# Two-layer MLP after attention: reciprocals into a PSUM bank of their own, weight splits spread over more steps, some low parts on GpSimd

### Which function is being tuned?

```python
# attn_out as x: 1536 tokens x 512; w_in 512 x 2048; w_out 2048 x 512
def _moe_ref(x, w_in, w_out):                     # layer 0
    h = x @ w_in
    sp = np.where(h > 20.0, h, np.log1p(np.exp(np.minimum(h, 20.0))))
    return (h * np.tanh(sp)) @ w_out

def _moe2_ref(x, w_in, w_out, a, b):              # layer 1
    h = x @ w_in
    h2 = h * h
    P = a[0] + a[1] * h + a[2] * h2 + a[3] * h2 * h
    Q = 1.0 + np.abs(b[0]) * np.abs(h) + np.abs(b[1]) * h2
    return (P / (Q + 1e-06)) @ w_out
```

### What was edited?

The reciprocal of both layers is written to bank 2 instead of over its operand in SBUF, and the multiply that follows reads it there. Hidden tiles rotate through three banks; the list `HID` names the bank of each tile of a chunk. Waits for a free bank use the distance to the last tile in the same bank (4, 3 or 2). Weight splits are spaced 5/4 steps instead of 1 in the first stage and 8/5 instead of 3/2 in the second. For the weight tiles 6 and up whose number leaves 1 when divided by 4, the low part of `w_out` is made by GpSimd and counted on a semaphore of its own.

```diff
+HID = (0, 1, 2) * 4 + (0, 1, 2, 1)
...
-        hid = [bank[i] for i in (7, 0, 1, 2)]
+        hid = [bank[i] for i in (7, 0, 1)]
+        inverse = bank[2][:, 0:HALF]
...
-        first_splits = {W_FROM + i: WRES + i for i in range(FT - WRES)}
-        second_splits = {LAG + 1 + i * 3 // 2: FT + i for i in range(FT)}
+        first_splits = {W_FROM + i * 5 // 4: WRES + i for i in range(FT - WRES)}
+        second_splits = {LAG + 1 + i * 8 // 5: FT + i for i in range(FT)}
+        def on_pool(w):
+            return isinstance(w, int) and w >= WRES and w % 4 == 1
+        def lows_of_out(w):
+            if not isinstance(w, int):
+                return w + 1, 0
+            there = sum(on_pool(j) for j in range(w + 1))
+            return w + 1 - there, there
+        def hid_gap(f):
+            return next(d for d in range(1, FT) if HID[f - d] == HID[f])
...
@@ TensorE, hidden
-                if layer == 0 and opening(c) and 0 < f < 4:
-                    pe.wait_ge(mx_ok, HEADS * QT - 1 + f // 3)
+                if layer == 0 and opening(c) and 0 < f < 3:
+                    pe.wait_ge(ex_ok, HEADS * QT - 1)
...
-                if layer == 1 and not (opening(c) and f < 4):
-                    pe.wait_ge(th_ok, n - TILES - 3)
-                elif layer == 1 or not (opening(c) and f < 4):
-                    pe.wait_ge(h_cp, n - 3)
-                z = hid[f % 4][:, 0:HALF]
+                gap = hid_gap(f)
+                if layer == 1 and not (opening(c) and f < gap):
+                    pe.wait_ge(th_ok, n - TILES - gap + 1)
+                elif layer == 1 or not (opening(c) and f < 3):
+                    pe.wait_ge(h_cp, n - gap + 1)
+                z = hid[HID[f]][:, 0:HALF]
@@ TensorE, output (the same in the weight loads and before the last reads)
-                pe.wait_ge(wo_lo, w + 1)
+                here, there = lows_of_out(w)
+                pe.wait_ge(wo_lo, here)
+                if there > 0:
+                    pe.wait_ge(wp_lo, there)
@@ VectorE, first_layer
+                if opening(c) and f == 0:
+                    dve.wait_ge(ex_ok, HEADS * QT)
                 dve.wait_ge(d_ok, n + 1)
-                nc.vector.reciprocal(t_d[:, j, :], t_d[:, j, :]).then_inc(rc_ok, 1)
+                if not (opening(c) and f == 0):
+                    dve.wait_ge(g_ok, n)
+                nc.vector.reciprocal(inverse, t_d[:, j, :]).then_inc(rc_ok, 1)
                 dve.wait_ge(rc_ok, n + 1)
                 dve.wait_ge(hu_ok, n + 1)
-                tt(t_g[:, j, :], t_g[:, j, :], t_d[:, j, :], ALU.mult).then_inc(g_ok, 1)
+                tt(t_g[:, j, :], t_g[:, j, :], inverse, ALU.mult).then_inc(g_ok, 1)
@@ VectorE, second_layer: the same, with
+                dve.wait_ge(g_ok, TILES + n)
@@ VectorE, step
-                if w is not None:
+                if w is not None and not on_pool(w):
@@ GpSimd, step, behind the low part of w_in
+                    if on_pool(w):
+                        pool.wait_ge(w_hi, 2 * w + 2)
+                        tt(w_tile(w % FT, 3), w_raw[:, w_slot(w)[0], 1, :], w_tile(w % FT, 2).bitcast(F32),
+                           ALU.subtract).then_inc(wp_lo, 1)
```

More of the change, by code:

```diff
@@ L160, in build @@
         w_hi = sem("w_hi")
-        wi_lo, wo_lo = sem("wi_lo"), sem("wo_lo")
+        wi_lo, wo_lo, wp_lo = sem("wi_lo"), sem("wo_lo"), sem("wp_lo")
         g1_ok, g2_ok = sem("g1_ok"), sem("g2_ok")
@@ L337, in load_w @@
                     wait(w_hi, 2 * free)
-                    sp.wait_ge(wo_lo, free)
+                    here, there = lows_of_out(free - 1)
+                    sp.wait_ge(wo_lo, here)
+                    if there > 0:
+                        sp.wait_ge(wp_lo, there)
                 sp.dma_start(w_raw[:, slot, 1, :], w_out[layer][:, f, :]).then_inc(wo_ld[slot], 16)
@@ L630, in copy_hidden @@
                     act.wait_ge(hu_ok, n - 1)
-                fn(t_h[:, j, :], hid[f % 4][:, 0:HALF], ACT.Copy).then_inc(h_cp, 1)
+                fn(t_h[:, j, :], hid[HID[f]][:, 0:HALF], ACT.Copy).then_inc(h_cp, 1)
             def first_front(c, f):
@@ L654, in second_layer @@
                 n, j = number(0, c, f), f % 2
-                x = hid[f % 4][:, 0:HALF]
+                x = hid[HID[f]][:, 0:HALF]
                 act.wait_ge(g1_ok, TILES + n + 1)
@@ L710, in chunk_before @@
                         act.wait_ge(wi_lo, 2 * FT)
-                        act.wait_ge(wo_lo, 2 * FT)
+                        here, there = lows_of_out(2 * FT - 1)
+                        act.wait_ge(wo_lo, here)
+                        act.wait_ge(wp_lo, there)
                     read_sums(b[0], b[1])
@@ L836, in clamp @@
                     dve.wait_ge(u_ok, n - 1)
-                nc.vector.tensor_scalar(t_e[:, j, :], hid[f % 4][:, 0:HALF], 20.0, None, ALU.min).then_inc(min_ok, 1)
+                nc.vector.tensor_scalar(t_e[:, j, :], hid[HID[f]][:, 0:HALF], 20.0, None, ALU.min).then_inc(min_ok, 1)
             def first_layer(c, f):
@@ L853, in second_layer @@
                 dve.wait_ge(poly_ok, 4 * n + 4)
-                tt(t_g[:, j, :], hid[f % 4][:, 0:HALF], t_g[:, j, :], ALU.mult).then_inc(th_ok, 1)
+                tt(t_g[:, j, :], hid[HID[f]][:, 0:HALF], t_g[:, j, :], ALU.mult).then_inc(th_ok, 1)
                 dve.wait_ge(dd_ok, n + 1)
-                nc.vector.reciprocal(t_d[:, j, :], t_d[:, j, :]).then_inc(rc_ok, 1)
+                dve.wait_ge(g_ok, TILES + n)
+                nc.vector.reciprocal(inverse, t_d[:, j, :]).then_inc(rc_ok, 1)
                 dve.wait_ge(rc_ok, TILES + n + 1)
                 dve.wait_ge(pp_ok, n + 1)
-                tt(t_g[:, j, :], t_g[:, j, :], t_d[:, j, :], ALU.mult).then_inc(g_ok, 1)
+                tt(t_g[:, j, :], t_g[:, j, :], inverse, ALU.mult).then_inc(g_ok, 1)
             def step(layer, c, f, w):
```

### What did one profiled run look like?

One profiled execution on the slowest core, in us unless ns is written; L12 is line 12 of the kernel. 1 busy time (PEld: TensorE's weight loads), 2 busy tenths in 40 slices (PEclk: granted clock), 3 DMA queues, 4 the chain that ended last, 5 costly groups with the idle time before them and its releaser, 6 DMA issues.

```text
span 837.3 us, 14860 instructions
## 1 busy us (share of the span) xinstructions
PE 778.6 (93%) x4368; PEld 727.2 (87%) x4368; DVE 748.8 (89%) x903; ACT 617.4 (74%) x1249; POOL 576.3 (69%) x552
## 2 busy tenths in 40 slices
PE   2799999999999899999999999998899999999997
PEld 1688888888888898999999999997788999999995
DVE  2688888988988799999889879999999999998996
ACT  1588788788788577777667666789778778777775
POOL 3325535545521699999879879998987777776775
PEclk9999999999999999999999999999999999999999
DMA  7545465465450033100000001222201001000001
GB/s 188 129 104 147 101 157 145 100 158 147 104 139 1 1 113 107 34 2 1 0 0 0 1 1 51 76 76 76 77 1 39 1 1 38 0 0 29 9 0 38
DMA packets 35929, 50.00 MB, mean 60 GB/s; under 512 B 4144, under 2 KB 20656, under 8 KB 35888
## 3 DMA queue, kind: packets, MB, share of 16 engines
q1 hardware_dynamic: 35888, 49.50, 22.6%
HBM read 26.29 MB, written 3.15 MB: 35 GB/s over the span
## 4 chain that ended last, share of the span: by engine, by line
PE 55%; POOL 16%; DVE 16%; issue 5%; SPq 3%; ACT 2%; DMA 2%; DVEq 0%; POOLq 0%; ACTq 0%
DVE t_d L856 7%; PE ps_o L445 7%; PE ps_t L431 6%; PE bank L505 6%; PE bank L504 6%; PE bank L503 6%; PE ps_s L416 6%; POOL t_g L971 4%; POOL t_u L968 3%; POOL g_lo L988 3%; PE bank L530 3%; PE bank L532 3%; PE bank L531 3%; PE bank L538 3%; PE bank L540 3%
## 5 line engine op out<-in xcount | busy, mean ns | idle before, releaser
L988 POOL TENSOR_TENSOR g_lo<-t_g,g_hi 128x384 fp32r<-128x384 f32 x128 | 132.1, 1032 | 71.8 <-ACT g_hi L672 71.8
L846 DVE RECIPROCAL t_d<-t_d 128x384 f32<-128x384 f32 x64 | 162.6, 2541 | 6.5 <-ACT t_d L651 6.4
L856 DVE RECIPROCAL t_d<-t_d 128x384 f32<-128x384 f32 x64 | 162.4, 2538 | 1.3 <-POOL t_d L980 1.3
L752 DVE TENSOR_SCALAR_CACHE_REDUCE prob<-ps_s 128x768 f32<-128x768 f32 x96 | 91.4, 953 | 39.2 <-PE ps_s L416 39.0
L577 ACT ACTIVATE pt_hi<-ps_t 128x384 fp32r<-128x384 f32 x192 | 85.7, 489 | 42.4 <-PE ps_t L431 40.5
L505 PE MATMUL bank<-x_hi,w_b 128*128 (+1 forms) x320 | 107.9, 337 | 0.0
L504 PE MATMUL bank<-x_lo,w_b 128*128 (+1 forms) x320 | 107.9, 337 | 0.0
L503 PE MATMUL bank<-x_hi,w_b 128*128 (+1 forms) x320 | 107.8, 337 | 0.0
L672 ACT ACTIVATE g_hi<-t_g 128x384 fp32r<-128x384 f32 x128 | 66.8, 522 | 55.3 <-DVE t_g L859 53.0
L568 ACT ACTIVATE prob<-prob,nmax 128x768 f32<-128x768 f32 x96 | 89.9, 936 | 19.6 <-DVE prob L752 19.6
L766 DVE TENSOR_TENSOR pt_lo<-ps_t,pt_hi 128x384 fp32r<-128x384 f32 x192 | 97.5, 548 | 3.3 <-ACT pt_hi L577 2.5
(11 more groups left out here) (121 smaller groups left out, 2237.9 us busy)
## 6 DMA issues: line engine op xcount, KB each, us to landing
w_raw<-moe_w_in_dram SPq DMA_DIRECT2D x32, 256.0 KB, 2.8
w_raw<-moe_w_out_dram SPq DMA_DIRECT2D x32, 256.0 KB, 2.7
q_raw<-q_dram SPq DMA_DIRECT2D x8, 384.0 KB, 4.4
k_raw<-k_dram SPq DMA_DIRECT2D x8, 384.0 KB, 5.0
v_raw<-v_dram SPq DMA_DIRECT2D x8, 384.0 KB, 3.2
qb<-q_hi SPq DMA_DIRECT2D x16, 192.0 KB
qa<-q_hi SPq DMA_DIRECT2D x16, 192.0 KB
qb<-q_lo SPq DMA_DIRECT2D x16, 192.0 KB
```

The costliest lines, as they stand in the source:

```text
L752: nc.vector.tensor_scalar(prob[:, t % 3, :].rearrange("p (o k) -> p o k", o=2), ps_s[:, t % 2, :, 0:HALF], MASKED, FAR, ALU.min, ALU.min, ...
L846: nc.vector.reciprocal(t_d[:, j, :], t_d[:, j, :]).then_inc(rc_ok, 1)
L856: nc.vector.reciprocal(t_d[:, j, :], t_d[:, j, :]).then_inc(rc_ok, 1)
L988: tt(g_lo[:, f % 4, :], t_g[:, f % 2, :], g_hi[:, f % 4, :].bitcast(F32), ALU.subtract).then_inc(gl_ok, 1)
```

### How fast was the old version?

| | before |
|---|---|
| median of 3 runs | 838.16 us |
| profiled execution | 839.15 us, span 837.3 us |
| TensorE matmul busy | 778.6 us (93%) |
| VectorE busy | 748.8 us (89%) |
| ScalarE busy | 617.4 us (74%) |
| GpSimd busy | 576.3 us (69%) |

### What happened to the run time?

Change in run time: +0.75%.

The changed kernel takes 844.38 us (median of 4 runs, 844.25 to 845.31), the kernel before 838.26 us beside it. The ratio is 1.0075, 95% interval 1.006 to 1.0089: it is slower by about 6 us. The profiled execution's span is 842.3 us against 837.3.

A forecast was written before the change was run, and what follows sets the result against it. TensorE was taken to set the MLP's pace, falling behind only in the two split stages, where VectorE is nearly always busy. 838.2 - 6 (second stage) - 2.5 (first) - 0.5 (tail) + 1.5 (GpSimd) gave about 830.7 us, range 826.5 to 836.

The forecast's parts named there:

- GpSimd's share: GpSimd: six more splits of about 1.4 us make it nearly full too; 1 to 2 us counted back.
- the spread of the splits: Second split stage: splits go from two in three steps to five in eight, helping cut a step from 5.1 to 4.35 us.
- the second stage: Second split stage, 560 to 620 us: shorter VectorE steps return about 6 us of the 8 to 9 TensorE loses.
- The first stage: First split stage, 300 to 340 us: multiply already fast, only two splits leave VectorE; 2 to 3 us less.
- The rival it named: Hidden tiles 15 and 1 wait for the tile two before, later splits add some; about 842 us, slower 0.09.
- The multiply: VectorE's multiply with both operands in SBUF, 1044 ns, comes down to the 546 ns of the one reading a bank.
- The tail: End of the kernel: its short last chain gives about 0.5 us.

### Why was the prediction wrong?

The forecast was 830.7 us, 7.5 us faster; the kernel became 6.1 us slower (844.38 against 838.26 us).

**The main cause.** TensorE sets the pace of the MLP and gets through the stages in which weights are split on the lead that it may run up over the other engines. The change cuts that lead in two places. It splits the later weight tiles of each stage (from tile 10 in the first, tiles 14 and 15 in the second) only two or three steps ahead of their hidden tile, where it was at least four; and it makes hidden tile 15 of a chunk wait until the tile two before is out of their common bank, where it was the tile four before. The later splits alone, made on the kernel before, took 851.5 us, 13.4 us more. The three-bank order alone, with the reciprocal left in SBUF, took 849.0 us, 10.7 us more. In the changed kernel's own trace TensorE stands 18.0 us in front of hidden tiles, 12.9 of them at tiles whose split comes late; before the change its list of waits in the MLP part names no hidden tile.

Put together one after another, the parts give the measured time. The reciprocal in bank 2 with the three banks taken in turn in the chunks with splits takes 830.5 us; with the change's order of banks 836.0; with GpSimd's share of the low parts too 840.7; with the later splits too, which is the changed kernel, 844.4. In this order the two cuts of the lead cost 5.5 and 3.7 us and GpSimd's share 4.7. The losses overlap, so another order would share them out otherwise; the changed kernel without GpSimd's share alone was not run.

**The step that failed: the spread of the splits was counted as relief.** The prediction lowered VectorE's load in the second stage from two splits in three steps to five in eight, and took TensorE's stalls as what VectorE's average step exceeds 4.22 us by: 5.1 us a step before and 4.35 after, 6 us returned. It never held the split's step against the step in which TensorE needs the tile. Weight tile 14 of layer 0 is split in step 12, two steps ahead; the weight tile of hidden tile 15 of layer 1 is split two steps ahead too. At tiles 10, 11, 14 and 15 of layer 0 TensorE's steps took 8.03, 5.71, 8.75 and 5.81 us against 4.18, 11.6 us over in all; at tiles 14 and 15 of layer 1's first chunk 8.56 and 8.44 us. The first stage, where 2.5 us were to be gained, went from 59.3 to 64.5 us, and the second, where 6 were, from 128.5 to 132.1. On the fastest kernel of the study (reciprocals in a bank, and no wait for the tile two before in a chunk with splits) the new split steps alone brought 826.2 to 840.2 us. Whether splits spread more thinly pay when each stays four steps ahead was not run.

**The rival it named was the right one, with too low a chance.** It said that tiles 15 and 1 wait for the tile two before and that late splits for tiles 14 and 15 add some, for about 842 us, and gave slower 9%. It looked for the loss in all eight chunks. With the bank and its order alone (836.0 us) the waits stand at tile 15 of the three chunks with splits, 2.6, 2.0 and 4.0 us, and the other five have none, nor have they in the changed kernel: only where weights are split does VectorE lie far enough behind TensorE. That 842 us lies near the measured 844.4 is in part luck, since five of the eight chunks lost nothing and GpSimd's share, which the rival did not count, cost 4.7 us. The two losses overlap, for a TensorE stopped at tile 14 by a split finds the bank of tile 15 free: 13.4 and 10.7 us alone, but taking the split steps back from the changed kernel returned only 3.7 us (840.7 us), because the waits at tile 15 then appeared (2.6, 2.7 and 4.3 us).

**GpSimd's share was counted as a gain with a small price.** The prediction took 1.5 us off VectorE for each and gave 1 to 2 us back for the whole kernel. Alone, the share made the kernel before 4.6 us slower and the fastest one (826.2 us) 5.4. GpSimd's step in the split stages was as long as VectorE's: four instructions of 1.28, 1.34, 1.28 and 0.99 us in a step of 4.95, one of them the product that the next reciprocal needs. The stretch of 300 to 340 us had it 19.43 us busy of 20, beside VectorE's 19.86; the prediction named only VectorE as full and reckoned GpSimd from about 3 us of layer work a step, where the first stage's three layer instructions take 3.6. With four of the six low parts made by nobody the kernel before gained 1.8 us; that is all their relief is worth there.

**The multiply was right.** It fell from 1044 to 554 ns (forecast 546), and VectorE got 50 us lighter. From tile 9 of layer 0's last chunk to tile 13 of layer 1's first the changed kernel took 90.1 us against 93.0, and lost this and more at the two tiles behind (17.0 us against 9.3). With the reciprocal in a bank and neither the late splits, nor the wait for the tile two before in a chunk with splits, nor the share, the kernel takes 826.2 us, 12.0 us faster than before.

Two terms of it were too small. In the first stage the prediction gave the multiply nothing, since it took 0.56 us there already. With the reciprocal in bank 2, three banks in turn and nothing else of the change, that stage took 56.1 us against 59.3: the multiply had held up GpSimd, whose `t_u` product fell from 1340 to 1015 ns. The tail was right in sign: from the last hidden tile's start to the end it took 18.8 us and now 15.9, 2.8 us less where 0.5 was forecast. The prediction counted the shorter multiply of one chain. In the trace before two waits for `g_lo` (the low part of a hidden tile, from GpSimd), 2.5 us in all, stand in the tail, and after the change none; that they went because VectorE, with shorter steps, no longer comes to the tail behind is the likely reading.

**The clock added to it.** Behind three of the four waits for late splits TensorE ran at half speed for a while. For the stretches of 2 us behind tile 10's wait in layer 0 (2.25 us idle) and tile 14's in layer 1 (3.74 us idle) the granted clock is 0.50, the 1.2 GHz level:

```profile
315.00:317.00 2.00, 2.00 (x8) 2.00 (x7) 2.00 (x3) 2.00 (x5) 1.93 (x2) 0.50 0.69 180
618.00:620.00 2.00, 2.00 (x8) 2.00 (x8) 1.57 (x2) 1.85 (x5) 2.00 (x3) 0.50 0.00 0
```

Each such spell adds about 1.5 us to its step: the step behind the first stall took 5.71 us against 4.17. The Trainium skill's page "TensorE: Matmul & The Clock Gate", in its section on what is actually happening, has the clock fall by idleness and come back with activity, and the trace agrees in kind: it fell behind idle times and was back at 1.00 within the step.

### What carries over to other kernels?

A stage in which a side job is spread over steps has two budgets: the load per step and the deadline of each piece. Check each piece's step against the step that consumes it, less the lead that the bounding engine may have, before the average. The same lead is spent when a rotation of buffers gets shorter: a ring whose length does not divide the loop has a shorter distance somewhere, and it should lie where the lead is small. Before work is moved from one full engine to another, look at the other's gaps in that stage, not at its share of the span.

### What did the runs show of the hardware that was not expected?

VectorE's multiply with both operands in SBUF was slow by waiting, not by its own rate. In the kernel before (timelines of VectorE and GpSimd):

```profile
722.85 1.04 DVE L859 TENSOR_TENSOR t_g<-t_g,t_d 128x384 f32<-128x384 f32 x1
```

```profile
722.47 1.02 POOL L980 TENSOR_TENSOR t_d<-t_d,t_e 128x384 f32<-128x384 f32 x1
```

GpSimd's add ends at 723.49, and the multiply ends 0.40 us behind it, at 723.89. Where the multiply begins first it is not held: in layer 0 it takes 0.56 us, and GpSimd's product beside it takes 1.42 us instead of 1.01. The first two lines are the kernel before, the last is GpSimd's product in the changed kernel:

```profile
406.64 0.56 DVE L849 TENSOR_TENSOR t_g<-t_g,t_d 128x384 f32<-128x384 f32 x1
406.65 1.42 POOL L971 TENSOR_TENSOR t_g<-t_h,t_u 128x384 f32<-128x384 f32 x1
...
406.72 1.01 POOL L1002 TENSOR_TENSOR t_g<-t_h,t_u 128x384 f32<-128x384 f32 x1
```

With one operand in a bank the multiply takes 0.55 us even when it begins after the add of layer 1. By the Trainium skill's page "SBUF — State Buffer", section "Who interferes with whom", a VectorE instruction with two SBUF inputs contends with a GpSimd instruction that reads SBUF, for ports that only one of them can hold at a time; the trace agrees, with about 0.4 to 0.5 us more for the later of the two. The gain is mutual: from 400 to 520 us GpSimd's `t_g` product fell from 1331 to 1017 ns, and in the stretch from 300 to 340 us VectorE's weight splits from 1507 to 1088 ns, though neither was changed.

An idle time of TensorE of 2.25 us (before tile 10 of layer 0) was followed by 1.2 GHz, while one of 2.51 us (before tile 15 of layer 1) was not: the matmuls behind that one start 0.17 to 0.18 us apart. The wait before the first output, at tile 4, is alike in the traces of both kernels (2.21 and 2.25 us): before the change it was followed by 1.2 GHz and a step of 8.18 us, after it by 2.4 GHz and one of 6.65. In the kernel before this cost nothing in the end: a kernel that differs only in the second stage had no slow spell at tile 4, and its tiles 4 to 16 took the same 59.3 us, for the later steps there wait for the other engines. So the length of a wait alone does not tell what it costs.
